# Routing logits of a banded attention with two expert layers behind it: stationary and moving operand exchanged

## The chip, the cores and the metric

One core of one Trainium2 chip runs the whole program in one launch. The metric is the device time of that core in microseconds (us), as the median over runs; lower is better. The time before is 910.58 us, the median of 3 runs (905.64 to 912.84).

## The reference

Three layers follow each other on 3,072 tokens of width 512. Attention has 4 batches, 8 heads, 768 positions and head width 64. Its output, with heads side by side, is the input `x` of a first expert layer that routes by capacity, and the output of that goes into a second one.

```python
# attention: a band of keys |i-j| < 16 and 24 block summaries (max of keys, mean of values)
scores_all = np.concatenate([scores_l_m, scores_s], axis=-1)
a = np.exp(scores_all - max); a = a / (a.sum(-1) + 1e-9)
attn = a @ np.concatenate([v, v_sum])

# first expert layer, N=3072, D=512, E=8 experts, F=1024
logits = x @ w_gate                    # [3072, 8]: the routing logits that the change touches
# tokens go to experts greedily by descending logit, at most N // E = 384 for one expert
out[mask_e] = relu(x[mask_e] @ w1[e]) @ w2[e]
# second expert layer: tokens with x @ w_skip > 0 go to their argmax expert and are added back
```

## The kernel before

The five engines each run a list of instructions of their own and meet at semaphores. Attention works in units: a unit `u` is one batch `b` and one pair of heads `hp` (U = 16 units, HP = 4 for a batch), and a unit has NG = 3 groups of 4 windows of 64 queries. So there are 48 groups, `n` = 0 to 47. For group `n`:

- TensorE computes `scores(n)` (L1179 adds the mask, L1182 multiplies) into one of three banks `SC`.
- VectorE takes the maxima (`maxima`, L816 and L819), ScalarE the exponentials with their sums (L651), VectorE the reciprocals (`recip`, L823 and L825), GpSimd the normalization (L471).
- TensorE transposes the probabilities (`probs_T`, L1191), VectorE copies them to SBUF (`evac_pT`, L831), TensorE multiplies by the values (`times_v`, L1204; its product for the first head of the pair goes to partitions 0 to 63 of the bank and that for the second to 64 to 127), and ScalarE copies the result to `xT` (`evac_o`, L660), which holds the features on partitions and the tokens along the row.

TensorE's order in iteration `n` of the loop over groups is written out by hand: `scores(n+3)`, `times_v(n-1)`, `probs_T(n)`, and in each third iteration (n % 3 == 2) the routing logits of the unit finished before, `logits(n // 3 - 1)` (L1218). VectorE's is `recip(n+1)`, `maxima(n+3)`, `evac_pT(n)`, then with n % 3 == 0 the block maxima of the keys (L789), with n % 3 == 2 in the first three batches `block_means` (L808, and L811 for the last quarter), and with n >= 12 and n % 12 == 2 `logits_in` (L835). ScalarE's is `exps(n+2)`, `evac_o(n-1)`, and with n % 3 == 2 the issue of the DMA that puts the block means beside the values (`load_block_means`, L289, `vw<-vs`). GpSimd normalizes and lays out keys and queries of later units (L457, L459, L465, L466), and fills constants between them.

`logits(u)` adds one head pair's part of the logits: for each of the batch's TB = 6 tiles of 128 tokens, 128 features by 128 tokens of `xT` are stationary, and a gate matrix `wg1` that is padded to 128 columns is the moving operand. The result has tokens on partitions, 8 experts a tile side by side in bank 7 (`LG`, its first 48 columns are `LGP`). It waits for `o_evac` of the unit, and, with hp == 0, for `logit_in`: the logits of the batch before must have been copied out of the bank. `logits_in(b)` copies them to `LM` for the routing. After the last group come the last logits, and VectorE begins the search for the experts' thresholds (L875 on) as soon as `LM` is whole; the first expert's products start when its tokens are known.

An fp32 product of one `matmul` call is issued as two pairs of weight load and MATMUL: 384 calls at L1204 are 768 instructions, and 96 calls at L1218 are 192. A transpose is issued as one.

Of the kernel before, what the change touches and what calls it, by code (L numbers as in the profile page):

```python
# [5 lines left out]
def banded_attention_two_moe_layers(nc, qT, kT, vwin, vblk, g1, w1a, w2a, skip2, g2, w1b, w2b, out):  # L6
    fp32, bf16, i32 = mybir.dt.float32, mybir.dt.bfloat16, mybir.dt.int32
    ALU = mybir.AluOpType
    ACT = mybir.ActivationFunctionType
# [3 lines left out]
    HP = H // 2  # L13
    U, S = qT.shape[0], qT.shape[2]
    B = U // HP
    DM, E = g1.shape
# [10 lines left out]
    NG = NW // GW  # L27
# [7 lines left out]
    TB = S // 128  # L35
    KC = DM // 128
# [8 lines left out]
    WIDE = 128  # L45
# [14 lines left out]
    with ctx:  # L60
        def sb(name, shape, dt=fp32):
            return ctx.enter_context(nc.sbuf_tensor(name, shape, dt))

        def sem(name):
            return ctx.enter_context(nc.semaphore(name))
# [5 lines left out]
        ident = sb("ident", [128, 128])  # L71
# [10 lines left out]
        revE = sb("revE", [128, E])  # L82
        iotaS = sb("iotaS", [128, NSLOT])
        cnt128 = sb("cnt128", [128, NT])
        wg1 = sb("wg1", [128, KC, WIDE + E * (TB - 1)])
        wg2 = sb("wg2", [128, KC, WIDE])


        LM = sb("LM", [128, NT, E])
# [49 lines left out]
        def sba(name, shape, dt=fp32):  # L139
            return att.enter_context(nc.sbuf_tensor(name, shape, dt))  # L140
# [15 lines left out]
        xT = sba("xT", [128, HP, N])  # L156
# [53 lines left out]
        bank = [ctx.enter_context(nc.psum_tensor(f"bank{i}", [128, 512], fp32)) for i in range(8)]  # L210

        SC, PT, OB, LG = bank[0:3], bank[3:5], bank[5:7], bank[7]
        LGP = LG[:, 0:TB * E]

        XB, HB, YB, SM, LP = bank[0:2], bank[2:4], bank[4:6], bank[6], bank[7]
        VTP, CNT, TAU = SM[:, 0:256], SM[:, 256:256 + WIDE], SM[:, 384:384 + WIDE]
# [7 lines left out]
        names = """q_in0 q_in1 q_in2 k_in0 k_in1 k_in2 v_in0 v_in1 v_in2 vb_in0 vb_in1 vb_in2 vb_in3 wg1_in const_in ident_ready zeros_ready pads_ready  # L224
            band_ready const_ready ksum_ready kw_ready kw_first qz_ready vb_sum vs_ready score_mm max_raw max_ready exp_done
            recip_ready norm_done sum_eps gaps_ready prob_tr prob_evac pv_done o_evac xr_tr xr_evac x_st0 x_st1 x_st2 x_st3
            logit_mm logit_in v_ready v_tr cnt_ready cnt_mm tau_diag tau_mm expert_ready expert_read rows_ready base_mm slot_ready
            onehot_ready blk_ready id_mm idp_ready ids_ready tok_c
            xg_in xg_tr xgT_ready w_in0 w_in1 w2_in0 w2_in1 h_mm h_act y_mm y_evac y_tr yT_ready l2_mm l2_evac y_out y_st y_written
            gate_sub gate_exp rows8_ready base8_mm teA_ready onehot2_ready id2_mm gid2_ready route2_ready  # L230
# [2 lines left out]
        s = {n: sem(n) for n in names}  # L233
# [50 lines left out]
        def load_block_means(eng, u):  # L284
            i, b, hp = u % NB, u // HP, u % HP
            eng.wait_ge(s["vs_ready"], b + 1)
            if u >= NB:
                eng.wait_ge(s["pv_done"], NG * (u - NB + 1))
            eng.dma_start(vw[i][KL:KW, :, :],  # L289
                          vs[b % 2][NSUM * hp:NSUM * hp + NSUM, :].unsqueeze(1).to_broadcast([NSUM, NW, 2 * D])) \  # L290
                .then_inc(s[f"v_in{i}"], 16)

        def own_part(spread_q, j):

            return spread_q[D * j:D * j + D, :, QW * j:QW * j + QW]

        def queries_of(q, j):

            return q[D * j:D * j + D, :].rearrange("d (w q) -> d w q", q=QW)
# [339 lines left out]
        def _(act):  # L639
            a = nc.scalar  # L640
# [5 lines left out]
            def exps(n):  # L646
                act.wait_ge(s["max_ready"], n + 1)
                if n >= NP:
                    act.wait_ge(s["prob_tr"], n - NP + 1)
                for w in range(GW):  # L650
                    ins = a.activation(pr[:, n % NP, w, :], SC[n % 3][:, KW * w:KW * w + KW], ACT.Exp, scale=SCALE,  # L651
                                       bias=nmx[:, n % NP, w:w + 1], accum_out=rsum[:, n % NP, w:w + 1])
                ins.then_inc(s["exp_done"], 1)

            def evac_o(n):
                act.wait_ge(s["pv_done"], n + 1)
                u, gr = divmod(n, NG)
                b, hp = divmod(u, HP)
                at = S * b + GW * QW * gr
                a.activation(xT[:, hp, at:at + GW * QW], OB[n % 2][:, 0:GW * QW], ACT.Copy).then_inc(s["o_evac"], 1)  # L660

            for u in range(2):
                act.wait_ge(s[f"q_in{u}"], 16)
                for j in range(2):
                    ins = a.activation(own_part(qz[u], j), queries_of(qc[u], j), ACT.Copy)
                ins.then_inc(s["qz_ready"], 1)
                exps(u)
            for n in range(GROUPS):
                if n + 2 < GROUPS:
                    exps(n + 2)  # L670
                if n >= 1:
                    evac_o(n - 1)
                if n % NG == NG - 1 and 2 <= n // NG + 1 < U:
                    load_block_means(act, n // NG + 1)
            evac_o(GROUPS - 1)

            for t in range(NT):
                act.wait_ge(s["xr_tr"], t + 1)
# [92 lines left out]
        def _(dve):  # L771
            o = Order(dve, s["vec"])
            ve = nc.vector
# [39 lines left out]
            def maxima(n):  # L813
                dve.wait_ge(s["score_mm"], n + 1)
                raw = SC[n % 3][:, GW * KW:GW * KW + GW]
                ve.tensor_reduce(raw, SC[n % 3][:, 0:GW * KW].rearrange("p (w c) -> p w c", w=GW), X, ALU.max,  # L816
                                 negate=True).then_inc(s["max_raw"], 1)
                dve.wait_ge(s["max_raw"], n + 1)
                ve.tensor_scalar(nmx[:, n % NP, :], raw, SCALE, None, ALU.mult).then_inc(s["max_ready"], 1)  # L819

            def recip(n):
                dve.wait_ge(s["exp_done"], n + 1)
                ve.tensor_scalar(rsum2[:, n % NP, :], rsum[:, n % NP, :], 1e-9, None, ALU.add).then_inc(s["sum_eps"], 1)  # L823
                dve.wait_ge(s["sum_eps"], n + 1)
                ve.reciprocal(rinv[:, n % NP, :], rsum2[:, n % NP, :]).then_inc(s["recip_ready"], 1)  # L825

            def evac_pT(n):
                dve.wait_ge(s["prob_tr"], n + 1)
                if n >= 2:
                    dve.wait_ge(s["pv_done"], n - 1)  # L830
                ve.tensor_copy(pT[:, n % 2, :], PT[n % 2][0:KW, :]).then_inc(s["prob_evac"], 1)  # L831

            def logits_in(b):
                dve.wait_ge(s["logit_mm"], b + 1)
                ve.tensor_copy(LM[:, TB * b:TB * b + TB, :], LGP.rearrange("p (t e) -> p t e", e=E)) \  # L835
                    .then_inc(s["logit_in"], 1)

            ve.memset(wg1[:, :, :], 0.0)
            ve.memset(wg2[:, :, :], 0.0).then_inc(s["pads_ready"], 1)
# [11 lines left out]
            for n in range(GROUPS):  # L851
                if n + 1 < GROUPS:
                    recip(n + 1)
                if n + 3 < GROUPS:
                    maxima(n + 3)
                evac_pT(n)
                if n % NG == 0 and n // NG + 2 < U:
                    block_maxima(n // NG + 2)
                if n % NG == 2 and n // (NG * HP) + 1 < B:
                    block_means(n // (NG * HP) + 1, n // NG % HP)  # L860
                if n >= NG * HP and n % (NG * HP) == 2:
                    logits_in(n // (NG * HP) - 1)
            logits_in(B - 1)
            dve.wait_ge(s["logit_in"], B)
# [299 lines left out]
        def _(pe):  # L1164
            mm, tr = nc.tensor.matmul, nc.tensor.transpose
# [28 lines left out]
            def times_v(n):  # L1194
                u, gr = divmod(n, NG)
                i = u % NB
                if gr == 0:
                    pe.wait_ge(s[f"v_in{i}"], 32 * (u // NB + 1))
                pe.wait_ge(s["prob_evac"], n + 1)
                if n >= 2:  # L1200
                    pe.wait_ge(s["o_evac"], n - 1)
                for w in range(GW):
                    for j in range(2):
                        ins = mm(OB[n % 2][D * j:D * j + D, QW * w:QW * w + QW], vw[i][:, GW * gr + w, D * j:D * j + D],  # L1204
                                 pT[:, n % 2, 128 * w + QW * j:128 * w + QW * j + QW], start=True, stop=True)
                ins.then_inc(s["pv_done"], 1)

            def logits(u):
                b, hp = divmod(u, HP)
                if u == 0:  # L1210
                    pe.wait_ge(s["wg1_in"], 16)
                pe.wait_ge(s["o_evac"], NG * (u + 1))
                if hp == 0 and b >= 1:
                    pe.wait_ge(s["logit_in"], b)
                for t in range(TB):
                    cover = hp == 0 and t == 0
                    wide = WIDE + E * (TB - 1) if cover else WIDE
                    ins = mm(LG[:, E * t:E * t + wide], xT[:, hp, S * b + 128 * t:S * b + 128 * t + 128], wg1[:, hp, 0:wide],  # L1218
                             start=cover, stop=(hp == HP - 1 and t == TB - 1))
                if hp == HP - 1:  # L1220
                    ins.then_inc(s["logit_mm"], 1)

            def x_rows_tile(t):
                if t >= 2:
# [11 lines left out]
            for n in range(GROUPS):  # L1236
                if n + 3 < GROUPS:
                    scores(n + 3)
                if n >= 1:
                    times_v(n - 1)  # L1240
                probs_T(n)
                if n >= NG and n % NG == 2:
                    logits(n // NG - 1)
            times_v(GROUPS - 1)
            logits(U - 1)


            HID = KC * FC
# [294 lines left out]
```

## Time and profile before

| what | value |
|---|---|
| time before, median of 3 runs | 910.58 us (905.64 to 912.84) |
| the profiled execution: its time | 909.39 us |
| its span in the trace | 907.6 us |
| mean granted TensorE clock | 0.987 of full speed |
| PE (TensorE matmul) busy | 860.7 us, 95% |
| PEld (TensorE weight load) busy | 587.5 us, 65% |
| DVE (VectorE) busy | 467.2 us, 51% |
| ACT (ScalarE) busy | 210.4 us, 23% |
| POOL (GpSimd) busy | 219.9 us, 24% |
| chain that ended last | PE 78%, DVE 12%, DMA 5%, issue 3%, POOL 2%, ACT 1% |

Attention takes the first 163 us; the rest is the two expert layers. The chain that ended last is followed back from the last instruction through what released each step, so its shares say which engine's work set the end. Busy time of PE is modelled from pipelined matmuls; the time from the start of one group of instructions to the start of the next is the better measure of what they cost. Times are microseconds from the start of the span unless marked ns.

### The profile page before, as it was taken

The page shows a single profiled execution, that of the slowest core. Times are in us where ns is not written, and L with a number is a line of the kernel's source. Part 1 is how long each engine was busy: PE and PEld are TensorE (multiplying, and loading weights), DVE is VectorE, ACT ScalarE, POOL GpSimd, SP SyncE. Part 2 cuts the span into 40 slices and gives each one's busy share as a digit, 9 for nine tenths or more (in the row PEclk, how much of TensorE's full clock was granted, in tenths as well). Part 3 has the DMA queues.
Part 4 walks back from the last instruction along what each step waited for, and adds up shares of the span by engine and source line. Part 5 has one row for each costly group of instructions (what it writes and reads, how often), then busy time and mean ns, then how long its engine had stood idle before and what let it go on. Part 6 is the DMA issues. An engine that isn't in the chain of part 4 may idle for free.

```text
span 907.6 us, 15611 instructions
## 1 busy us (share of the span) xinstructions
PE 860.7 (95%) x5204; PEld 587.5 (65%) x5204; DVE 467.2 (51%) x2118; ACT 210.4 (23%) x662; POOL 219.9 (24%) x321
## 2 busy tenths in 40 slices
PE   4899999798899999999999999999999999999997
PEld 4789888686346455464646555564877776867775
DVE  8688886577777676667677676160270000000000
ACT  4456665320102121211202121221110111101010
POOL 3578875001030120203021020302012121212111
PEclk8799999899999999999999999999999999999999
DMA  7987751345070522507061431646788989888880
GB/s 206 273 234 213 228 162 48 116 164 188 33 257 34 198 92 89 189 12 266 24 239 51 163 126 56 220 178 208 238 291 324 344 311 337 304 333 321 316 299 15
DMA packets 69271, 174.78 MB, mean 193 GB/s; under 512 B 6064, under 2 KB 10672, under 8 KB 69216
## 3 DMA queue, kind: packets, MB, share of 16 engines
q1 hardware_dynamic: 54600, 143.99, 46.3%
q0 software_dynamic: 6960, 21.69, 6.9%
q10 hardware_dynamic: 7656, 8.36, 2.8%
q8 instruction: 35, 0.57, 0.3%
q14 instruction: 20, 0.16, 0.1%
HBM read 149.19 MB, written 23.59 MB: 190 GB/s over the span
## 4 chain that ended last, share of the span: by engine, by line
PE 78%; DVE 12%; DMA 5%; issue 3%; POOL 2%; ACT 1%; SPq 0%; DVEq 0%; POOLq 0%; ACTq 0%
PE bank L1297 15%; PE bank L1311 15%; PE bank L1421 14%; PE bank L1432 14%; DVE junk L913 3%; PE bank L1182 3%; PE bank L1204 3%; PE bank L1191 2%; PE bank L1455 2%; DMA vw<-vs 2%; PE bank L1218 2%; PE bank L1370 1%; DMA kc<-in_kT 1%; PE bank L1447 1%; PE bank L1286 1%
## 5 line engine op out<-in xcount | busy, mean ns | idle before, releaser
L1297 PE MATMUL bank<-xgT,W 128*128 128x384 f32 x512 | 179.9, 496 | 0.6 <-ACT xgT L686 0.6
L1311 PE MATMUL bank<-W,hT 128*128 128x512 f32 x384 | 178.8, 602 | 0.0
L913 DVE TENSOR_SCALAR_CACHE_REDUCE junk<-Vt,cand 128x192 bf16<-128x192 f32 x376 | 136.1, 410 | 4.8
L1421 PEld LDWEIGHTS bank<-x2T,W 128*128 128x128 f32 x1152 | 131.4, 192 | 7.7 <-issue 7.7
L1421 PE MATMUL bank<-x2T,W 128*128 128x128 f32 x1152 | 131.8, 275 | 0.0
L1432 PE MATMUL bank<-W,h2T 128*128 128x512 f32 x288 | 126.6, 592 | 0.0
L1297 PEld LDWEIGHTS bank<-xgT,W 128*128 128x128 f32 x512 | 90.3, 190 | 53.4 <-issue 3.6
L1070 DVE SCALAR_TENSOR_TENSOR o<-bank,gate,x 128x512 f32<-128x512 f32 x18 | 13.4, 750 | 211.6 <-PE bank L1432 211.6
L1311 PEld LDWEIGHTS bank<-W,hT 128*128 128x128 f32 x384 | 67.1, 190 | 58.0 <-issue 56.0
L1432 PEld LDWEIGHTS bank<-W,h2T 128*128 128x128 f32 x288 | 53.3, 190 | 60.3 <-issue 60.3
L651 ACT ACTIVATE pr<-bank,nmx 128x120 f32<-128x120 f32 x192 | 66.7, 364 | 34.2 <-DVE nmx L819 19.2
L752 ACT ACTIVATE h2T<-bank 128x512 f32<-128x512 f32 x36 | 21.5, 597 | 220.0 <-PE bank L1421 220.0
L691 ACT ACTIVATE hT<-bank 128x384 f32<-128x384 f32 x64 | 31.4, 490 | 150.3 <-PE bank L1297 150.3
L1182 PEld LDWEIGHTS bank<-kw,qz 128*128 128x128 f32 x384 | 55.8, 209 | 1.7
L471 POOL TENSOR_TENSOR pr<-pr,rinv 128x480 f32<-128x480 f32 x48 | 47.3, 985 | 33.4 <-DVE rinv L825 32.0
L1182 PE MATMUL bank<-kw,qz 128*128 128x120 f32 x384 | 55.2, 291 | 0.0
L280 POOL TENSOR_TENSOR hot_id<-hot,pnum 128x384 bf16<-128x384 f32 x7 | 8.2, 1166 | 186.7 <-DVE hot L977 186.7
L928 DVE TENSOR_SCALAR_CACHE_REDUCE reached<-bank 128x7 f32<-128x7 f32 x120 | 19.9, 166 | 62.1 <-PE bank L1370 60.2
L595 POOL COPY now_s<-sidx 128x1 int32 (+1 forms) x18 | 3.3, 183 | 193.3 <-DVE o L1070 193.3
L1370 PEld LDWEIGHTS bank<-cnt,same_e 128*128 128x128 bf16 x136 | 13.2, 97 | 50.7 <-DVE junk L913 45.1
L557 POOL DMA_INDIRECT xg<-x_rows,gidx x24 | 23.6, 985 | 91.3 <-DVE gidx L893 86.4
L564 POOL DMA_INDIRECT out<-yb,tok_i x24 | 23.6, 985 | 84.1 <-ACT yb L695 81.3
(262 smaller groups left out, 1076.8 us busy)
## 6 DMA issues: line engine op xcount, KB each, us to landing
W<-in_moe_w SPq DMA_DIRECT2D x52, 2048.0 KB, 8.0
vw<-in_vwin SPq DMA_DIRECT2D x16, 576.0 KB
qc<-in_qT SPq DMA_DIRECT2D x16, 384.0 KB, 6.6
kc<-in_kT SPq DMA_DIRECT2D x16, 384.0 KB, 7.8
vb<-in_vblk SPq DMA_DIRECT2D x16, 384.0 KB, 6.8
x_rows<-xr SPq DMA_DIRECT2D x24, 256.0 KB, 2.1
y_rows<-yb ACTq DMA_DIRECT2D x24, 256.0 KB
vw<-vs ACTq DMA_DIRECT2D x14, 144.0 KB
```

The source lines that it names most:

```text
L471: g.tensor_tensor(pr[:, n % NP, :, :], pr[:, n % NP, :, :], rinv[:, n % NP, :].unsqueeze(2).to_broadcast([128, GW, KW]), ALU.mult) \
L557: g.indirect_dma_start(out=xg[:, j, :], out_offset=None, in_=x_rows, in_offset=bass.IndirectOffsetOnAxis(ap=gidx[:, j:j + 1], axis=0)) \
L564: g.indirect_dma_start(out=out, out_offset=bass.IndirectOffsetOnAxis(ap=tok_i[:, j:j + 1], axis=0), in_=yb[:, j, :], in_offset=None).then_ ...
L651: ins = a.activation(pr[:, n % NP, w, :], SC[n % 3][:, KW * w:KW * w + KW], ACT.Exp, scale=SCALE, bias=nmx[:, n % NP, w:w + 1], accum_out= ...
L691: a.activation(hT[:, r, :], HB[r % 2][:, 0:CAP], ACT.Relu).then_inc(s["h_act"], 1)
L913: ins = ve.tensor_scalar(junk[:, c, :], Vt[:, :], cand[:, c:c + 1].bitcast(fp32), 0.0, ALU.is_ge, ALU.add, accum_out=cnt[:, c:c + 1])
L1182: ins = mm(SC[n % 3][:, KW * w:KW * w + KW], qz[u % 2][:, GW * gr + w, :], kw[u % 2][:, GW * gr + w, :], start=False, stop=(w == GW - 1))
L1204: ins = mm(OB[n % 2][D * j:D * j + D, QW * w:QW * w + QW], vw[i][:, GW * gr + w, D * j:D * j + D], pT[:, n % 2, 128 * w + QW * j:128 * w + ...
L1297: ins = mm(HB[r % 2][:, 0:CAP], w1[:, c, 128 * r:128 * r + 128], xgT[:, c, :], start=(c == 0), stop=(c == KC - 1))
L1311: ins = mm(YB[j % 2][:, :], hT[:, r, 128 * j:128 * j + 128], w2[:, r, :], start=(r == 0), stop=(r == FC - 1))
L1421: ins = mm(HB2[h][:, 128 * c:128 * c + 128], W1[:, par, k * F + at:k * F + at + 128], x2T[par][:, k, :], start=(k == 0), stop=(k == KC - 1))
L1432: ins = mm(YB2[par][:, :], h2T[:, f, :], W2[:, par, f * DM:f * DM + DM], start=(f == 0), stop=(f == FC - 1))
```

## The change

`logits(u)` exchanges its operands. The gate weights, padded to 32 columns, are stationary, and the features of `xT` move, 256 tokens at a time, in three products: product `k` takes tokens 256k to 256k+255 of the batch and writes partitions 32k to 32k+31, columns 0 to 255 of bank 7. The result has experts on partitions and must be turned. So once a batch ScalarE copies 96 x 256 elements from the bank to `lgT` (`evac_logits`, in iteration n % 12 == 3), TensorE transposes `lgT` in two pieces of 96 x 128 into columns 256 to 447 of the same bank (`logit_rows`, n % 12 == 4), and VectorE's `logits_in` moves from n % 12 == 2 to n % 12 == 5 and reads 8 of each 32 columns. The wait for `logit_in` in `logits` with hp == 0, which comes in the iteration n % 12 == 5, stays as it was.

```diff
-        wg1 = sb("wg1", [128, KC, WIDE + E * (TB - 1)])
+        wg1 = sb("wg1", [128, KC, 32])
+        lgT = sb("lgT", [3 * 32, S // 3])
@@
-        LGP = LG[:, 0:TB * E]
+        LGP = LG[:, S // 3:S // 3 + TB * 32]
@@ ScalarE
+            def evac_logits(b):
+                act.wait_ge(s["logit_mm"], b + 1)
+                a.activation(lgT[:, :], LG[0:96, 0:S // 3], ACT.Copy).then_inc(s["lgT_ready"], 1)
@@
                 if n >= 1:
                     evac_o(n - 1)
+                if n >= NG * HP and n % (NG * HP) == 3:
+                    evac_logits(n // (NG * HP) - 1)
@@
             evac_o(GROUPS - 1)
+            evac_logits(B - 1)
@@ VectorE
             def logits_in(b):
-                dve.wait_ge(s["logit_mm"], b + 1)
-                ve.tensor_copy(LM[:, TB * b:TB * b + TB, :], LGP.rearrange("p (t e) -> p t e", e=E)) \
-                    .then_inc(s["logit_in"], 1)
+                dve.wait_ge(s["logit_tr"], b + 1)
+                ve.tensor_copy(LM[:, TB * b:TB * b + TB, :].rearrange("p (k i) e -> p k i e", k=3),
+                               LGP.rearrange("p (i k e) -> p k i e", k=3, e=32)[:, :, :, 0:E]).then_inc(s["logit_in"], 1)
@@
-                if n >= NG * HP and n % (NG * HP) == 2:
+                if n >= NG * HP and n % (NG * HP) == 5:
                     logits_in(n // (NG * HP) - 1)
@@ TensorE, logits(u)
-                for t in range(TB):
-                    cover = hp == 0 and t == 0
-                    wide = WIDE + E * (TB - 1) if cover else WIDE
-                    ins = mm(LG[:, E * t:E * t + wide], xT[:, hp, S * b + 128 * t:S * b + 128 * t + 128], wg1[:, hp, 0:wide],
-                             start=cover, stop=(hp == HP - 1 and t == TB - 1))
+                for k in range(3):
+                    at = S * b + S // 3 * k
+                    ins = mm(LG[32 * k:32 * k + 32, 0:S // 3], wg1[:, hp, :], xT[:, hp, at:at + S // 3],
+                             start=(hp == 0), stop=(hp == HP - 1))
@@
+            def logit_rows(b):
+                pe.wait_ge(s["lgT_ready"], b + 1)
+                for i in range(TB // 3):
+                    ins = tr(LGP[:, 96 * i:96 * i + 96], lgT[:, 128 * i:128 * i + 128], ident[0:96, 0:96])
+                ins.then_inc(s["logit_tr"], 1)
@@
                 if n >= NG and n % NG == 2:
                     logits(n // NG - 1)
+                if n >= NG * HP and n % (NG * HP) == 4:
+                    logit_rows(n // (NG * HP) - 1)
             times_v(GROUPS - 1)
             logits(U - 1)
+            logit_rows(B - 1)
```

## Rows read from the trace of the kernel before

**Rows 1.** Groups by line, 41 to 155 us: count, busy us, mean ns, idle before.
```profile
L1204 PE MATMUL bank<-pT,vw 120*64 120x64 f32 x640 | 27.4, 228 | 3.1 <-DMA vw<-vs 3.1
...
L1218 PE MATMUL bank<-wg,xT 128*128 128x128 f32 (+1 forms) x165 | 20.9, 276 | 0.0
...
L808 DVE TENSOR_REDUCE vs<-vb 96x32 f32<-96x1024 f32 x11 | 13.3, 1205 | 0.0
```

**Rows 2.** One unit: length, busy PE, PEld, DVE, ACT, POOL, clock, DMA share, GB/s.
```profile
85.42:93.63 8.21, 8.21 (x102) 7.59 (x100) 7.34 (x18) 4.62 (x24) 6.46 (x10) 1.00 0.76 205
```

**Rows 3.** TensorE's matmuls in order of time, 90.0 to 93.7 us: start, length.
```profile
90.00 0.37 PE L1179 MATMUL bank<-band,spread 67*128 67x480 bf16 x1
90.20 1.05 PE L1182 MATMUL bank<-kw,qz 128*128 128x120 f32 x8
91.18 0.69 PE L1204 MATMUL bank<-pT,vw 120*64 120x64 f32 x16
91.80 0.65 PE L1191 MATMUL bank<-ident,pr 128*120 128x128 f32 x4
92.29 1.50 PE L1218 MATMUL bank<-wg,xT 128*128 128x128 f32 x12
93.63 0.37 PE L1179 MATMUL bank<-band,spread 67*128 67x480 bf16 x1
```

**Rows 4.** The same in the window 91.18 to 91.20 us alone.
```profile
91.18 0.28 PE L1204 MATMUL bank<-pT,vw 120*64 120x64 f32 x2
```

**Rows 5.** VectorE, then TensorE, in iteration n = 17, with unit 4's logits.
```profile
76.37 1.21 DVE L808 TENSOR_REDUCE vs<-vb 96x32 f32<-96x1024 f32 x1
77.50 0.23 DVE L823 TENSOR_SCALAR rsum<-rsum 128x4 f32<-128x4 f32 x1
...
75.49 1.56 PE L1218 MATMUL bank<-wg,xT 128*128 128x168 f32 x12
76.90 0.37 PE L1179 MATMUL bank<-band,spread 67*128 67x480 bf16 x1
```

**Rows 6.** VectorE and TensorE in iteration n = 29, then in n = 41.
```profile
111.24 1.21 DVE L808 TENSOR_REDUCE vs<-vb 96x32 f32<-96x1024 f32 x1
...
111.83 0.37 PE L1179 MATMUL bank<-band,spread 67*128 67x480 bf16 x1
...
144.82 0.67 DVE L823 TENSOR_SCALAR rsum<-rsum 128x4 f32<-128x4 f32 x1
...
145.34 0.37 PE L1179 MATMUL bank<-band,spread 67*128 67x480 bf16 x1
```

**Rows 7.** Who waited for whom, 40 to 165 us: total, times, longest.
```profile
PE bank L1204 <- DMA vw<-vs: 3.1, 5, 1.2
...
PE bank L1191 <- POOL pr L471: 1.1, 1, 1.1
```

**Rows 8.** Three stretches with a pause of TensorE or behind one, as rows 2.
```profile
30.20:33.60 3.40, 1.53 (x13) 1.32 (x11) 2.49 (x6) 0.90 (x5) 0.99 (x1) 1.00 1.04 336
33.60:40.40 6.80, 6.32 (x50) 5.78 (x51) 4.59 (x11) 3.11 (x16) 5.67 (x8) 0.50 1.03 275
...
43.80:47.20 3.40, 2.19 (x30) 1.91 (x29) 2.61 (x7) 1.60 (x9) 2.35 (x4) 1.00 0.95 248
```

**Rows 9.** TensorE in order of time: a pause, and the group behind it.
```profile
34.08 1.12 PE L1204 MATMUL bank<-pT,vw 120*64 120x64 f32 x16 [2.35 <-issue]
...
36.04 0.61 PE L1179 MATMUL bank<-band,spread 67*128 67x480 bf16 x1
...
40.23 1.00 PE L1218 MATMUL bank<-wg,xT 128*128 128x168 f32 x6
```

**Rows 10.** The end of attention in order of time.
```profile
161.06 0.38 ACT L660 ACTIVATE xT<-bank 128x256 f32<-128x256 f32 x1 [2.15 <-PE bank L1204]
161.50 1.60 PE L1218 MATMUL bank<-wg,xT 128*128 128x128 f32 x12 [0.48 <-ACT xT L660]
163.14 0.21 DVE L835 COPY LM<-bank 128x48 f32<-128x48 f32 x1 [3.35 <-PE bank L1218]
```

More of the change, by code:

```diff
@@ L226, in banded_attention_two_moe_layers @@
             recip_ready norm_done sum_eps gaps_ready prob_tr prob_evac pv_done o_evac xr_tr xr_evac x_st0 x_st1 x_st2 x_st3
-            logit_mm logit_in v_ready v_tr cnt_ready cnt_mm tau_diag tau_mm expert_ready expert_read rows_ready base_mm slot_ready
+            logit_mm lgT_ready logit_tr logit_in v_ready v_tr cnt_ready cnt_mm tau_diag tau_mm expert_ready expert_read rows_ready base_mm slot_ready
             onehot_ready blk_ready id_mm idp_ready ids_ready tok_c
```

## The prediction

> **What bounds the kernel now.** The chain that ended last gives TensorE 78% of the span. I then asked for the groups by line inside attention, where the change lies. The logits (L1218) have no idle time before them, and VectorE's block means (L808) cost 1.2 us each, which matters below [rows 1]. In one unit of three groups TensorE is busy for all 8.21 us, VectorE for 7.34 and GpSimd for 6.46 [rows 2]. So TensorE sets the pace, but a unit that TensorE did in less than about 7.4 us would be VectorE's. Third came TensorE's order of time: a group takes 2.29 us (90.00 to 92.29), and the logits 1.34 us (92.29 to 93.63) with nothing waiting [rows 3]. Last, the waits: between 40 and 165 us L1204 waits five times for the block means' DMA, 3.1 us together, and L1191 once for GpSimd, 1.1 us [rows 7]. What TensorE saves just ahead of such a wait is lost.
>
> **The price of one logits call.** Twelve MATMULs of 128 columns in 1.34 us are 0.112 us each [rows 3]. The new call has 3 products, so 6 instructions of 256 columns, 0.223 us each if the time goes with the columns. One after another they take 1.34 us, as before: swapping operands saves nothing unless the three partition groups run side by side. The nearest rows are L1204's, whose products go to two halves of the partitions. Sixteen instructions of 64 columns would take 16 x 0.056 = 0.90 us alone; they take 0.62 us from their start to L1191's (91.18 to 91.80), with weight load and everything else in it [rows 3]. And within 20 ns of the start two have begun [rows 4]. The first two in the program are the two passes of one product, for the same half. If order were strict, the second would start behind the first; so I read the pair as one from each half, and take it that each half runs its own queue. Two side by side are 0.45 us. What is left is the price of changing between wide and narrow: 90.20 to 91.18 is 0.98 us for 8 x 0.112 = 0.89, which leaves 0.09; 0.62 - 0.45 leaves 0.17; and 91.80 to 92.29 is 0.49 for 4 x 0.112 = 0.45, which leaves 0.04 [rows 3]. Together 0.30 us a visit. Three side by side then cost 2 x 0.223 + 0.30 = 0.75 us, a saving of 0.59 us. The bounds: if the pair at the start were strict order with neighbours overlapping, the six take four slots, 0.89 + 0.30 = 1.19 us, a saving of 0.15; with no overlap 1.34 + 0.30 = 1.64, a loss of 0.30. I take 0.75, since L1204 is the same kind of product.
>
> The Trainium skill (TensorE: Matmul & The Clock Gate, "Part 3: Packing small matmuls") says that matmuls start and end strictly in program order. By it the call would take the four slots, and the sum below would be about 4 us higher; rows 4 speak against it.
>
> **Where the saving counts.** Of the 16 calls, those of units 0, 2, 6 and 10 are followed by one of L1204's waits for the DMA and that of unit 7 by the wait for GpSimd [rows 7]. For units 2, 6 and 10 that is in the code: ScalarE issues the next batch's first block means only after `block_means` of the same iteration. They give nothing. Units 4, 8 and 12 come behind the wait below. Units 1, 3, 5, 9, 11 and 13 save 6 x 0.59 = 3.5 us. Unit 14's call lies ahead of a copy that ends little before TensorE is free: I take 0.4. From this I take 0.5 us off for VectorE, 7.34 us busy in a unit that shrinks from 8.21 to 7.62 [rows 2]. Sum: 3.4 us saved.
>
> **The wait that becomes exposed.** In iteration n % 12 == 5 TensorE runs `probs_T(n)`, then `logits` with hp == 0, which waits for `logit_in` of the batch before. VectorE's copy was three iterations ahead; now it stands in the same iteration, behind `evac_pT(n)`, which needs the very transposes just issued, and behind `block_means`. So TensorE stands still while VectorE does both. Queued behind it are `scores(n+4)` and `times_v(n)`; VectorE's next maxima wait for those scores, so that nothing is caught up. At n = 17 `block_means` starts at 76.37 and lets go at 77.50 [rows 5]; the copy is 0.21 us and a hand-over 0.06 (161.44 to 161.50) [rows 10], so TensorE starts at 77.76. The call takes 0.66 us (its 0.09 of entering fell in the wait), so the next scores come at 78.42 instead of 76.90: 1.5 us lost, the cheaper call counted. At n = 29 `block_means` starts at 111.24, ends its turn 1.13 us later at 112.37, and the scores come at 113.30 instead of 111.83: 1.5 us [rows 6]. At n = 41 there are no block means: VectorE is free at 144.82, the scores come at 145.75 instead of 145.34, 0.4 us [rows 6]. Together 3.4 us lost.
>
> **What is added.** Two transposes a batch on TensorE, 0.12 us each by L1191 (0.49 us for four) [rows 3]; three batches lie in TensorE's stream: 3 x 0.25 = 0.75 us. Should they also pay for the change of width, 0.3 us more each. ScalarE's copy of 96 x 256 is like L660's, 0.38 us [rows 10], three times in an engine busy 4.62 of 8.21 us [rows 2], so it is hidden; uncovered it would cost those 0.38 us each. Its result is wanted an iteration later. `wg1`'s smaller clearing lies before the first keys have landed: nothing. At the end of attention, 161.50 to 163.14 is 1.64 us [rows 10]. The new chain: 0.45 for the streams, 0.26 for what the last matmul takes beyond its slot (1.60 - 1.34), 0.05 for the load, 0.38 for ScalarE's copy, two hand-overs of 0.06, and 0.43 for two transposes (0.65 for four less two slots of 0.11). That makes 1.69, no gain and no loss.
>
> Sum without the clock: -3.4 + 3.4 + 0.8 = +0.8 us.
>
> **The clock.** The new pauses are long: 75.49 to 77.76, 2.3 us, and 2.2 us at n = 29. In the trace, a stretch with TensorE busy 1.53 of 3.40 us ran at 1.00, and the one behind it at 0.50 (1.2 instead of 2.4 GHz) for 6.8 us [rows 8]; the pause was the 2.35 us ahead of 34.08 [rows 9]. With 2.19 of 3.40 us busy the clock stayed [rows 8]. My pauses are like the first, when they fall wholly into what the chip looks at. At 0.50 a group takes 4.19 us (36.04 to 40.23) [rows 9] for 2.29, so 6.8 us hold 1.62 groups, worth 3.7 us: a fall costs 3.1 us. One of the two is the likeliest to bring it. That gives +3.9 us: 913.3 for the profiled execution (909.4), whose time lies 1.2 us under the median of 910.58; as a median, 914.5.
>
> **Rivals.**
> - The same with no fall: 910.6 + 0.8 = 911.4. For it: the pauses are a bit shorter than 2.35 us. Against: rows 8.
> - The same with two falls: 917.6.
> - Neighbours overlap in pairs only, the strict order: each of the 9 calls that count loses 0.44 us more, +4.0: 915.4 with no fall, 918.5 with one.
> - The change doesn't do what it says, no overlap: 0.89 us more for each of 9 calls, and 0.3 for the five ahead of a wait: +9.5 with no fall, 920.9. Against it L1204's 0.62 us.
> - Slower for a reason of its own: the pause at n = 41 brings a fall too. It is 1.1 us long (143.94 to 145.09), like the one that the clock outlived [rows 8]. Three falls give 910.6 + 0.8 + 9.3 = 920.7; it decides from the third on.
> - Faster: the wait for `logit_in` costs nothing, because VectorE had made TensorE wait there anyway. Then 910.6 + 0.8 - 3.4 - 1.8 (the three calls' own saving) = 906.2. Against: PE is busy for all of 8.21 us [rows 2].
>
> **Chances.** One fall 0.36, none 0.27, two 0.13, pairs only 0.08, no overlap 0.05, three falls 0.05, faster 0.06. The range reaches from the faster case to just under no overlap and three falls, 906 to 920. A measurement of this kernel can tell about 1% from no change (9.1 us). Slower by over 1% (above 919.7) are the cases of no overlap and three falls and a little of two falls: 0.11. Faster by over 1% (below 901.5) would need all 16 calls to pay in full and no wait: 0.02. Within 1%: 0.87.
>
> **What would show it.** L1218's successor: 6 MATMULs of about 0.3 us, three starting within 30 ns of each other, and 0.75 us from its start to the next L1179 minus L1191's lead. In strict order, 1.19. Units without a wait: 7.6 us. At n = 17 and 29 a pause of TensorE of about 2.3 us that ends with VectorE's copy to `LM`, and at n = 41 of 1.1. The granted clock at 0.50 in one stretch behind one of them. The end of attention, 163.1 before, at 163.9 with no fall and 167.0 with one. I am wrong if VectorE has its block means done before the pause, if the narrow products lengthen each other, or if the clock doesn't react to pauses of 2.3 us.

## The result and the profile after

The changed kernel takes 931.14 us (median of 5 runs, 921.89 to 931.88) beside 912.03 us for the kernel before on the same chips: a ratio of 1.018, 95% interval 1.014 to 1.023. It is slower, by 19 us between the two medians and by some 16 us by the ratio, where my sum gave 914.5 and I had put 0.87 on a difference of less than 1%. It lies outside my range of 906 to 920. The profiled execution took 921.89 us (span 920.1), the quickest of the five; the others lie at 927.6 to 931.9. Its mean TensorE clock is 0.975, theirs 0.968. So the two profiles, before (909.39) and after, show 12.5 us of the loss and not all of it.

In them the whole difference lies in attention. VectorE's last copy to `LM`, which ends it, starts at 178.10 us instead of 163.14 [rows 10]: 15.0 us. What follows takes 742.0 us to the end of the span, and 744.5 before.

Two stretches, attention from 30 us on before and after, with the columns of rows 2. Before:

```profile
30.00:163.00 133.00, 124.19 (x1463) 113.67 (x1461) 105.32 (x248) 76.73 (x382) 95.25 (x136) 0.97 0.64 184
```

After:

```profile
30.00:178.00 148.00, 119.84 (x1372) 99.49 (x1370) 103.34 (x248) 78.13 (x386) 95.24 (x136) 0.92 0.60 163
```

TensorE is busy for 4 us less and the stretch is 15 us longer, at a lower mean clock. The change did what it says, and the gain was eaten by standing still and by the lower clock behind it. The waits of the changed kernel between 40 and 185 us (total, times, longest) name where:

```profile
PE bank L1212 <- DMA vw<-vs: 18.2, 5, 5.1
...
PE bank L1225 <- DVE LM L843: 5.2, 3, 2.1
```

(L1212 is `times_v`, L1204 before; L1225 is the logits' line, L1187 the scores' first, L1199 `probs_T`.) The second line is the pause that I forecast. The first answers to the 3.1 us of [rows 7]: the waits for the block means' DMA have grown by 15 us. Three of the five are at the starts of batches 1, 2 and 3:

```profile
68.18 1.02 PE L1212 MATMUL bank<-pT,vw 120*64 120x64 f32 x16 [4.64 <-DMA vw<-vs]
...
107.92 1.12 PE L1212 MATMUL bank<-pT,vw 120*64 120x64 f32 x16 [5.14 <-DMA vw<-vs]
...
147.10 1.12 PE L1212 MATMUL bank<-pT,vw 120*64 120x64 f32 x16 [3.87 <-DMA vw<-vs]
```

They are 13.7 us together; before, the same three were 1.6 us (the first is shown below). Another 2.5 us were added at about 46 us, at the start of unit 2, where the kernels of this study wait between 0 and 7.3 us. This is the first batch start in the changed kernel, TensorE beside the queues of ScalarE (ACTq) and SyncE (SPq):

```profile
59.43 0.63 PE L1225 MATMUL bank<-xT,wg 128*32 128x256 f32 x6
59.99 0.38 PE L1187 MATMUL bank<-band,spread 67*128 67x480 bf16 x1
...
61.19 0.69 PE L1212 MATMUL bank<-pT,vw 120*64 120x64 f32 x16
...
61.71 0.79 ACTq L290 DMA_DIRECT2D vw<-vs  x1
...
61.91 0.33 SPq L324 DMA_DIRECT2D vw<-in_vwin  x1
```

And this is the same place in the kernel before:

```profile
60.47 0.79 ACTq L289 DMA_DIRECT2D vw<-vs  x1
...
60.62 0.69 PE L1204 MATMUL bank<-pT,vw 120*64 120x64 f32 x16
...
61.35 0.33 SPq L323 DMA_DIRECT2D vw<-in_vwin  x1
...
63.70 0.28 PE L1204 MATMUL bank<-pT,vw 120*64 120x64 f32 x2 [0.72 <-DMA vw<-vs]
```

Two transfers start here. ScalarE issues the small one (144 KB, the block means of the batch that begins, wanted by the next `times_v` but one) as soon as VectorE has them: VectorE's time. SyncE issues a burst of 1.7 MB (values, blocks, queries and keys of later units) as soon as `times_v` of the old unit is done: TensorE's time. (At the start of batch 3 the burst is the values of one unit alone, 576 KB, and the wait is the shortest of the three, 3.87 us.) Before, the small one was ahead by 0.88 us and could be used 3.2 us after its issue. The shorter logits brought the burst 0.7 us nearer, the lead is 0.20 us, and the small one can be used only 6.5 us after its issue. At the other two batch starts it is 100.97 against 101.14, and 141.39 against 141.60. That is the theory "lead": the small transfer has lost its start over the burst. Its rival "pause" says that the wait for `logit_in` and the clock falls behind it are the loss.

### The profile page after: what moved, and what is told of

Same layout as the page of the kernel before. It is cut to its first block, busy times and chain, and to the rows that moved or that the text cites. A ratio compares the mean times of both kernels' runs of the same rounds, so it can differ in the third digit from the quotient of the medians.

```text
span 920.1 us, 15439 instructions
## 1 busy us (share of the span) xinstructions
PE 856.6 (93%) x5116; PEld 573.6 (62%) x5116; DVE 464.9 (51%) x2118; ACT 211.9 (23%) x666; POOL 220.2 (24%) x321
## 4 chain that ended last, share of the span: by engine, by line
PE 76%; DVE 15%; DMA 5%; issue 2%; POOL 0%; SPq 0%; ACT 0%; DVEq 0%; POOLq 0%
PE bank L1313 16%; PE bank L1327 15%; PE bank L1437 14%; PE bank L1448 13%; DMA vw<-vs 4%; DVE junk L921 4%; PE bank L1190 3%; PE bank L1212 3%; PE bank L1471 2%; PE bank L1199 2%; PE bank L1386 1%; PE bank L1463 1%; DVE vs L816 1%; DVE pT L839 1%; DMA kc<-in_kT 1%
## 5 line engine op out<-in xcount | busy, mean ns | idle before, releaser
L1190 PEld LDWEIGHTS bank<-kw,qz 128*128 128x128 f32 x384 | 58.9, 219 | 1.9
L1212 PE MATMUL bank<-pT,vw 120*64 120x64 f32 x768 | 36.6, 244 | 23.2 <-DMA vw<-vs 19.5
L1190 PE MATMUL bank<-kw,qz 128*128 128x120 f32 x384 | 57.9, 301 | 0.0
L839 DVE COPY pT<-bank 120x512 f32<-120x512 f32 x48 | 33.2, 691 | 31.5 <-PE bank L1199 30.5
L1212 PEld LDWEIGHTS bank<-pT,vw 120*64 120x64 f32 x768 | 29.6, 152 | 30.8 <-DMA vw<-vs 21.2
```

Source lines behind the costliest of these rows:

```text
L1190: ins = mm(SC[n % 3][:, KW * w:KW * w + KW], qz[u % 2][:, GW * gr + w, :], kw[u % 2][:, GW * gr + w, :], start=False, stop=(w == GW - 1))
```

## The experiments

The ratios are to the kernel before, with 95% intervals. The "lead" is the time from ScalarE's issue to SyncE's at the start of batch 1, and the waits are TensorE's in the profiled execution: for `vw<-vs` at the three batch starts, and for `logit_in`.

| kernel | lead, us | waits for vw<-vs, us | wait for logit_in, us | ratio (interval) |
|---|---|---|---|---|
| before | 0.88 | 1.6 | none | 1 |
| changed | 0.20 | 13.7 | 5.2 | 1.018 (1.014 to 1.023) |
| before, small DMA held back | -0.05 | 15.0 | none | 1.022 (1.018 to 1.027) |
| before, some logits left out | 0.21 | 13.0 | none | see below |
| changed, padded | 0.85 | 2.3 | 5.2 | 1.0035 (1.0005 to 1.0066) |
| changed, issue order | 0.88 | 4.0 | 5.2 | 1.0035 (1.0001 to 1.0068) |
| changed, copy first | 0.20 | 13.2 | 1.0 | 1.011 (1.006 to 1.016) |
| changed, both | 0.88 | 4.0 | 0.3 | 0.996 (0.994 to 0.998) |

Six more kernels stand with their numbers further down.

**The old kernel with the small DMA held back.** One wait in `load_block_means`:

```diff
             eng.wait_ge(s["vs_ready"], b + 1)
+            if hp == 0 and b >= 1:
+                eng.wait_ge(s["pv_done"], NG * u)
```

> The kernel before with its old logits, only that ScalarE's DMA of a later batch's first block means also waits for pv_done of the unit before, the same event that releases SyncE's burst, so that the small DMA loses its lead of 0.9 us. Theory 'lead': the old kernel shows the new kernel's loss: waits of 4 to 6 us for vw<-vs at three places and 10 to 20 us slower than before. Theory 'pause', or that the narrow products as such are the cost: no more than 2 us slower.

Measured: 930.7 us, ratio 1.022 (1.018 to 1.027). The old logits, no transposes, no moved copy, and the loss is there. ScalarE issues at 61.90 and SyncE at 61.85, and TensorE waits 5.7, 5.7 and 3.6 us at the batch starts.

**The old kernel with less to do.** Units 2, 6 and 10 leave out half of their products:

```diff
-                for t in range(TB):
+                for t in range(TB if hp != 2 or b + 1 == B else TB // 2):
```

> The kernel before, unchanged in form, that leaves out half of the logits' products of units 2, 6 and 10 (the contribution of that head pair to tiles 3 to 5 of the batch), so that TensorE has 0.67 us less to do just ahead of the three batch starts and nothing else differs. The routing of some tokens differs for it; tiles of the later layers should not. Theory 'lead': less work makes the old kernel slower by 8 to 18 us, with waits of some 5 us for vw<-vs at the three places and attention ending 8 us or more later. Any theory in which the cost lies in the narrow products, the transposes or the moved copy: up to 2 us faster.

Measured: 915.97 us, ratio 1.006 (1.004 to 1.009), less than forecast, and the total misleads. Attention ends at 179.13 us, 16 us later than before, with 13.0 us of waits at the batch starts. But the other routing, which comes of the products left out, left one tile fewer in the last layer, which I had said it would not. VectorE's combining line in the profiles of before and of this kernel, with its count at the x:

```profile
L1070 DVE SCALAR_TENSOR_TENSOR o<-bank,gate,x 128x512 f32<-128x512 f32 x18 | 13.4, 750 | 211.6 <-PE bank L1432 211.6
```
```profile
L1070 DVE SCALAR_TENSOR_TENSOR o<-bank,gate,x 128x512 f32<-128x512 f32 x17 | 12.7, 750 | 198.0 <-PE bank L1432 198.0
```

What follows attention takes 730.8 us here and 744.5 before. So the end of attention is what may be compared, and there 2 us less work for TensorE made the old kernel 16 us slower.

**The changed kernel with more to do.** Behind the logits of units 2, 6 and 10:

```diff
+                if hp == 2 and b + 1 < B:
+                    for k in range(3):
+                        mm(LG[96:128, 0:212], wg1[:, hp, :], xT[:, hp, S * b:S * b + 212], start=True, stop=True)
```

> The changed kernel with three more narrow products of 212 columns (to partitions 96 to 127, which nobody reads) behind the logits of units 2, 6 and 10, about 0.67 us of TensorE work each, so that the release of SyncE's burst comes as late as before the change. Theory 'lead': more work makes it faster: the lead of the small DMA is 0.9 us again, the three waits shrink to about 0.7 us, 8 to 18 us faster than the changed kernel. Theory 'pause': 1 to 2 us slower than the changed kernel.

Measured: 914.1 us, ratio 1.0035 (1.0005 to 1.0066). Three times 0.65 us of useless work (from the start of the logits to the next scores it is 1.21 us there, 60.89 to 62.10, and 0.56 in the changed kernel, 59.43 to 59.99) take most of the loss away. Together the three runs show that the lost lead is the main cause: taking it away makes the old kernel slow, in two ways, and giving it back makes the changed one fast.

**The pause.** VectorE's copy goes ahead of `evac_pT` in its iteration:

```diff
+                if n >= NG * HP and n % (NG * HP) == 5:
+                    logits_in(n // (NG * HP) - 1)
                 evac_pT(n)
@@
-                if n >= NG * HP and n % (NG * HP) == 5:
-                    logits_in(n // (NG * HP) - 1)
```

> The changed kernel, with VectorE's copy of the logits ahead of evac_pT in the same iteration (n % 12 == 5) instead of behind evac_pT and block_means. TensorE's wait for logit_in should go. Theory 'lead': 5 us of pauses go (2.1, 2.1 and 1.1), so 4 to 8 us faster than the changed kernel, and the waits for vw<-vs stay at some 5 us each. Theory 'pause': 14 to 18 us faster, back to the kernel before or under it.

Measured: 922.3 us, ratio 1.011 (1.006 to 1.016). The wait for `logit_in` is down to 1.0 us; the 13.2 us at the batch starts stay. So the pause is not the main term. The median is 8.8 us below that of the changed kernel, a little more than forecast, but the two intervals overlap. And in the two profiles attention ends only 1.0 us earlier (178.10 to 177.14), because a new wait for `vw<-vs` of 2.4 us came at 95.32, with the clock at 0.50 behind it. What the pause is worth is better read from the pair with the issue order, below.

**An order between the queues, first form.** SyncE waits for the landing of the small DMA at the batch starts:

```diff
+                if (u - NB + 1) % HP == 0 and u - NB + 1 < U:
+                    first = u - NB + 1
+                    sp.wait_ge(s[f"v_in{first % NB}"], 32 * (first // NB + 1))
                 load_v(u)
```

> The changed kernel, with one order added: at the start of each later batch SyncE issues its burst of loads (values of unit 6, 10, 14 and what follows) only when the block means of unit 4, 8, 12 have landed beside their values. Theory 'lead' (the cheaper logits let TensorE release the burst 0.7 us earlier, so that the block means' small DMA, which VectorE sets, lands behind or between 1.7 MB instead of ahead of it): the three long waits of times_v for vw<-vs, 5.1 us at most and some 15 us together, go back to under 1 us each, and the low clock behind them goes; 10 to 20 us faster than the changed kernel, 911 to 920. Theory 'pause' (the wait for logit_in and the clock falls that it brings are the cost): within 3 us of the changed kernel.

Measured: 920.8 us, ratio 1.011 (1.007 to 1.014), just outside what I expected. The waits at the batch starts are down to 1.0 us each, so the cause is hit, but two new ones have come behind them, 2.3 and 3.1 us. The burst, the next small DMA and the `times_v` that wants it, in this kernel:

```profile
66.70 0.33 SPq L324 DMA_DIRECT2D vw<-in_vwin  x1
...
69.81 0.79 ACTq L290 DMA_DIRECT2D vw<-vs  x1
...
77.16 0.69 PE L1215 MATMUL bank<-pT,vw 120*64 120x64 f32 x16 [2.26 <-DMA vw<-vs]
```

SyncE's burst is held back so long that it now stands 3.1 us ahead of the next unit's small DMA, which in the kernel before came 5.4 us behind its burst (61.35 and 66.78). I take it for the same collision, one unit later; no run tests that. At the third batch start, where the burst is 576 KB, the small DMA stands 3.1 us behind as well (143.34 and 146.45), and no wait follows.

**Second form: only the order of issue.** ScalarE raises a semaphore behind its issue:

```diff
+            if u >= 2:
+                eng.sem_inc(s["vs_issued"], 1)
@@ SyncE
+                if u >= 4:
+                    sp.wait_ge(s["vs_issued"], u - 3)
                 load_v(u)
```

> The changed kernel with the issue order alone (SyncE's burst behind ScalarE's issue of the block means), the copy of the logits left where the change put it. With the copy alone moved the ratio to before was 1.0113, with both it was 0.996. If the late DMA and the pause for logit_in are two terms that add, the pause is worth about 0.7%: 1.000 to 1.005 here. If the one only costs when the other is there: under 1.000, or above 1.010.

> The kernel before, with one order added: SyncE's burst of loads for a unit is issued only once ScalarE has issued the block means' DMA that belongs two units earlier (a semaphore that ScalarE raises behind the issue). Theory 'lead': the old kernel mostly has that order already, by 0.9 us; within 4 us of before, rather faster (the waits of 3 us together shrink a little). If it is clearly slower, holding the burst back costs more than it saves.

> The changed kernel with both mended: the logits' copy ahead of evac_pT in its iteration, and SyncE's burst behind ScalarE's issue of the block means. Theory 'lead' plus the pause as a second term: the saving of the narrow products is left, 0.6 us in 6 to 10 units less 0.8 us for the transposes: 3 to 6 us under the kernel before, with waits for vw<-vs under 1 us each. If some cost of the change is still hidden (narrow products that let the clock fall, say), it stays above the kernel before.

Measured: on the changed kernel 912.5 us, ratio 1.0035 (1.0001 to 1.0068); on the kernel before 910.8 us, 0.999 (0.998 to 1.001), nothing; with the copy first as well 907.6 us, 0.996 (0.994 to 0.998). The waits at the batch starts are 4.0 us, not under 1 us each as I expected; what is left there was not taken apart. The four corners are 1.018 (neither), 1.011 (copy), 1.0035 (order) and 0.996 (both): 0.7% for the pause with or without the order, 1.5% for the lead with or without the pause. With the order in place the intervals lie apart (1.0001 to 1.0068, 0.994 to 0.998), so there the pause's cost is shown; in the profiles it is 2.1 us of attention (its end goes from 167.33 to 165.25). Within the intervals the two terms add, and with both gone the narrow logits are worth 0.4%, within what the expectation gave.

**The block means earlier.** VectorE does them at n % 3 == 1 instead of 2:

```diff
-                if n % NG == 2 and n // (NG * HP) + 1 < B:
+                if n % NG == 1 and n // (NG * HP) + 1 < B:
```

> The changed kernel with the block means one iteration earlier and nothing else. Theory 'lead': the lead of the small DMA over the burst is restored without any order between the queues and without padding, and block_means no longer stands in the pause for logit_in either, which shrinks from 2.1 to about 1 us: 18 to 26 us faster than the changed kernel, 905 to 913.

> The kernel before with the block means one iteration earlier and nothing else. It tells how much of the gain of the run with all three edits belongs to the old logits too: 2 to 5 us faster than before if the batch starts are bound by the block means; no change if they aren't.

> Both mends and VectorE's block means one iteration earlier (n % 3 == 1 instead of 2), so that ScalarE's DMA is issued at once in its iteration and not when VectorE gets there. In the run with both mends 10.9 us of waits for vw<-vs and some 3.3 us of ScalarE standing at each batch start are left. 3 to 8 us faster than that run (907.6), so 900 to 905. If those waits are covered by other work of TensorE: within 1 us of it.

Measured: on the changed kernel 909.1 us, ratio 0.998 (0.995 to 1.001), no longer distinguishable from before, with 3.7 us of waits for `vw<-vs` in all of attention. The wait for `logit_in` hardly moved, 4.6 us with 1.9 at most, against what I expected. On the kernel before 910.2 us, 0.999 (0.996 to 1.002): no gain there. With both mends 905.6 us, 0.9945 (0.992 to 0.997), the fastest kernel of this study. The lead is large there, ScalarE at 57.14 against SyncE at 59.57, and all waits for `vw<-vs` together are 3.7 us:

```profile
57.14 0.80 ACTq L290 DMA_DIRECT2D vw<-vs  x1
59.57 0.33 SPq L326 DMA_DIRECT2D vw<-in_vwin  x1
```

Its median is 2 us under that of the kernel with the two mends alone, less than the 3 to 8 expected, and the intervals overlap: that the third edit adds to them is not shown. The profile shows what it takes back: the waits for `vw<-vs` go from 10.9 to 3.7 us, but those for `logit_in` come back, from 0.3 to 2.7 us, where the block means of iteration n = 16 now stand ahead of VectorE's copy (they start at 72.23, the copy at 74.66).

**The clock.** Filler for TensorE ahead of the three late `times_v`:

```diff
+                if n % (NG * HP) == 1 and n > 1:
+                    pe.wait_ge(s["o_evac"], n - 2)
+                    for _ in range(18):
+                        mm(OB[(n - 1) % 2][:, 0:128], ident[:, :], ident[:, :], start=True, stop=True)
                 if n >= 1:
                     times_v(n - 1)
```

> The changed kernel with 18 products of the identity (128 columns each, about 4 us of TensorE work, written to a bank half that times_v overwrites) ahead of the times_v that waits for vw<-vs in iterations 13, 25 and 37. The DMA takes as long, so by itself the filler costs 0 to 1 us each. If the clock falls because TensorE stands still there, the low stretches behind the three waits go, at 3 us each: 5 to 9 us faster than the changed kernel. If the falls have nothing to do with these waits: 0 to 3 us slower.

In the changed kernel, the stretch with the long wait and the one behind it (columns of rows 2):

```profile
61.20:68.10 6.90, 2.35 (x30) 2.07 (x29) 3.87 (x12) 3.12 (x17) 5.75 (x14) 1.00 0.83 201
68.40:71.70 3.30, 3.30 (x27) 3.06 (x24) 0.95 (x3) 1.75 (x9) 0.98 (x2) 0.50 0.47 165
```

With the filler:

```profile
61.00:68.00 7.00, 7.00 (x71) 6.20 (x72) 6.07 (x15) 3.51 (x20) 5.80 (x14) 1.00 0.85 233
68.00:72.00 4.00, 2.79 (x36) 2.52 (x35) 0.00 (x0) 0.44 (x2) 2.92 (x5) 1.00 0.96 274
```

The granted clock no longer goes to 0.50 (1.2 GHz) behind any of the three waits, and over attention its mean is 0.97 instead of 0.92. It still does so during the wait that ends at 48.6 us, 7.3 us long here, and at about 124 us, behind the second wait for `logit_in`. The time is 923.4 us, ratio 1.0145 (1.011 to 1.018). The median is 7.7 us under that of the changed kernel, as the expectation gave for falls that come from the waits, but the two intervals overlap. So that standing still brings these three falls is shown by the rows; that they cost some 7 us in time is likely and not shown. An estimate from the rows of the changed kernel is near it: behind the three waits TensorE was busy at 0.50 for 11.4 us (3.4, 4.8 and 3.2), and half of that is 5.7.

## Why the prediction was wrong, step by step

**The price of a call: right.** The new call in the changed kernel, TensorE's matmuls in order of time, and the same asked for the window 90.83 to 90.85 us alone:

```profile
90.25 0.65 PE L1199 MATMUL bank<-ident,pr 128*120 128x128 f32 x4
90.83 0.63 PE L1225 MATMUL bank<-xT,wg 128*32 128x256 f32 x6
91.40 0.38 PE L1187 MATMUL bank<-band,spread 67*128 67x480 bf16 x1
```
```profile
90.83 0.42 PE L1225 MATMUL bank<-xT,wg 128*32 128x256 f32 x3
```

Three of the six start within 20 ns. I read them as one of each product, as in [rows 4]: the partition groups run side by side and each keeps its own order. From one unit's scores to the next across the logits it is now 2.95 us, and 3.63 before: 0.68 us saved where I had 0.59. By the rule of strict program order in the Trainium skill (TensorE: Matmul & The Clock Gate, "Part 3: Packing small matmuls") the six would have taken four slots, as I worked out in the prediction, and the saving would have been 0.15 us; the trace, with 0.68 saved, doesn't agree.

**The pause: right.** Forecast 2.3, 2.2 and 1.1 us, together 5.6; the trace shows 5.2 in three, 2.1 at most. At n = 17 TensorE and VectorE read:

```profile
80.53 0.65 PE L1199 MATMUL bank<-ident,pr 128*120 128x128 f32 x4
83.30 0.63 PE L1225 MATMUL bank<-xT,wg 128*32 128x256 f32 x6 [2.11 <-DVE LM L843]
```
```profile
81.22 0.69 DVE L839 COPY pT<-bank 120x512 f32<-120x512 f32 x1 [0.17 <-PE bank L1199]
81.83 1.20 DVE L816 TENSOR_REDUCE vs<-vb 96x32 f32<-96x1024 f32 x1
82.95 0.19 DVE L843 COPY LM<-bank 128x48 f32<-128x48 f32 x1
```

The copy waits for the transposes' copy and the block means, and TensorE for all three. Taking the pause away gave 0.7% with the issue order in place, some 5 us between the medians (912.5 and 907.6).

**The end of attention: right in kind.** ScalarE's copy is at 177.25 and takes 0.38 us, the transposes follow at 177.68 and VectorE's copy at 178.10. From the last logits (176.56) that is 1.54 us; I had 1.69, and before it was 1.64.

**"They give nothing": wrong, and this is the step that failed.** For units 2, 6 and 10 I took the saved time as lost, since a DMA wait follows. That holds the moment of landing fixed. But TensorE releases the burst with the very work that the shorter logits bring forward, so the landing is not fixed. I had the chain from VectorE to ScalarE to the small DMA, and not what else is issued at that moment and on whose time. The lead of 0.9 us stood in the trace of before (60.47 against 61.35), and a saving of 0.6 us set against it would have shown that the order was at risk; what a smaller lead costs was in no row yet. The term is not 0 but about 1.5%: 12 us more of waits at the three batch starts of the profiled execution, and the lower clock behind them.

**The clock: right in kind, but with falls that the sum didn't have.** I had the clock fall behind one of the pauses for `logit_in`. In the profiled execution of the changed kernel it held through all three; at n = 17:

```profile
79.00:82.40 3.40, 2.18 (x29) 1.76 (x27) 3.17 (x7) 2.56 (x14) 3.24 (x5) 1.00 1.01 274
82.40:85.80 3.40, 2.50 (x32) 1.93 (x33) 1.64 (x5) 0.73 (x6) 2.47 (x3) 1.00 0.41 123
```

It fell behind or during the waits for `vw<-vs` instead, the one at 46 us and the three at the batch starts, which my sum didn't have. But that is one execution. Five profiles have the same pauses of 2.1 us at n = 17 and 29 (the changed kernel, the padded one, the first form of the order, the issue order alone and the filler), and behind five of the ten the clock went to 0.50: behind both with the issue order alone, behind the one at n = 17 with the first form, behind the one at n = 29 with the padding and with the filler. In the kernel with the issue order alone, the pause that ends at 78.43 and the stretch behind it:

```profile
75.00:78.40 3.40, 1.32 (x22) 0.96 (x20) 3.15 (x9) 2.44 (x13) 2.79 (x5) 1.00 0.96 307
78.80:82.10 3.30, 3.30 (x27) 2.57 (x23) 0.52 (x1) 0.00 (x0) 1.99 (x2) 0.50 0.03 6
```

So one fall for two such pauses, as I had it, is what these profiles show on average; that the changed kernel's own profile has none behind them says little. The price was too high: these five falls lasted 3.4 us each, not the 6.8 of [rows 8], and cost some 1.7 us each, not 3.1 (an estimate: half of the time that TensorE was busy at 0.50).

**The rivals.** None had a transfer that comes later for it. No overlap (920.9) and three falls behind the pauses (920.7) came nearest to 931.14, for reasons that the traces deny: the groups run side by side, and none of the changed kernel's falls stood behind a pause for `logit_in`.

**What stays open.** In the profile the terms are +15.1 (all waits for `vw<-vs`, of them 12.0 at the batch starts), +5.2 (pause), some +0.8 (transposes, not priced by a run) and -10.9 (16 calls at 0.68), together 10.2 us of the 15.0 by which attention grew. The lower clock is enough for the other 4.8 us: from 30 us on TensorE was busy at 0.50 for 20.1 us in the changed kernel and for 6.5 before, and half of the difference is 6.8 us. That is an estimate, and it can be no more, since the lower clock costs nothing where TensorE waits anyway. The wait at about 46 us moved between 0 and 7.3 us from kernel to kernel and isn't explained; in the changed kernel the small DMA had a lead of 2.9 us there (37.79 and 40.73) and still could be used only 8.3 us after its issue (46.07), so the lead alone does not decide everywhere. Nor do the runs show why the small DMA is usable after 6.5 us instead of 3.2 when its lead is 0.20 us: how the queues share the transfer engines is in no row that I have.

## What to carry to other kernels

Time saved ahead of a wait is not simply lost: ask which transfers the saved engine releases, and on whose time the transfer that is waited for is issued. Where two queues issue at nearly the same moment and the small transfer is the urgent one, write the order down (a semaphore behind the issue cost nothing measurable here: 0.999, 0.998 to 1.001) instead of leaving it to the balance of two engines. And where a result buffer is read back in the iteration in which its writer needs it again, put the read first in that iteration.

## What the runs showed of the hardware

- Three 32-column groups of TensorE run side by side in fp32: three of the six instructions start within 20 ns at 90.83. Three streams of 256 columns, each in two passes, take 0.68 us less than twelve instructions of 128. A visit to the narrow form costs some 0.25 us over its two slots of 0.223 us (an estimate: 90.25 to 91.40 is 1.15 us, less 0.45 for four transposes, less 0.45).
- At the start of batch 1 a lead of 0.88 us or of 0.20 us in the issue of a 144 KB transfer ahead of a 1.7 MB burst went with its use 3.2 or 6.5 us after the issue; with the burst 0.05 us ahead it was 7.3 us (61.90 to 69.22). Where the burst was 576 KB, a lead of 0.21 us gave 5.7 us (141.39 to 147.10).
- Behind the same pause of TensorE of 2.1 us the granted clock stayed at 1.00 five times and went to 0.50 five times, in five profiles. Behind or during each of the changed kernel's waits of 3.7 to 5.1 us it went to 0.50.
